# Attention, routed experts and a channel MLP on one core: where the first expert's weight pieces are made, when routing steps are queued, and dummy products in TensorE's waits

### What is the reference?

```
# 1 attention with a decaying state
for t in range(S):
    cur = einsum('bhd,bhe->bhde', u[None] * kt, vt)
    y[:, :, t] = einsum('bhd,bhde->bhe', rt, state + cur)
    state = w[None, :, :, None] * state + einsum('bhd,bhe->bhde', kt, vt)
# 2 one expert for each token; a token can keep the expert of the token in front of it
fresh_e = argmax(logits[b, s])
e = fresh_e if s == 0 or local_gate[b, s] < 0.5 else prev_e
p = exp(logits - max); p /= p.sum() + 1e-09
out[b, s] = p[e] * (relu(x[b, s] @ w1[e]) @ w2[e])
# 3 layer norm, MLP, residual
ch = relu(xn @ w_ch1) @ w_ch2 ; return x + ch
```

### Which lines change?

Nothing that is computed for the output changes, and the large products are the same. The order on each engine does.

1. **Weight pieces of expert 0.** `hi` moves one round up (rounds 5 to 10). `lo` leaves the rounds: POOL makes its two behind the 12 scatters, DVE its four behind `meta`, after a wait until all scatters have landed. SP no longer loads expert 2's weights; ACT does at the start of the first expert tile.
2. **Rounds.** ACT makes all eight `dv` activations in one go, ahead of `xTa` and `yTs`. DVE masks the scores behind `stsum` and `kT`.
3. **Routing.** In phase 0 the mask `keep` is made by ACT; DVE's scan moves from the end of round 10 to behind X in round 11; the gate value goes behind X of round 12 together with `places`. The sum of exponentials and its inverse get a helper of their own (`exp_sums`), which in phase 1 stands ahead of the wait for the expert columns.
4. **Registers.** `meta` is laid out anew, and a single load fetches ten numbers at once; SP takes its numbers in the same way.
5. **Dummy products.** 131 products of zeros (128x128, bf16, into bank 1) stand in PE's queue between the last block and the first tile: 6, 5, 14, 12, 4, 70 and 20.
6. **MLP weights.** DVE makes two of its four pieces of the first MLP matrix with the last tile's relus, the other two behind the last normalised rows; PE starts with half the pieces and waits for the rest at f = 6.

```diff
-        LATE_LO = (NT - 3, NT - 1, NT, NT + 1)
+        CH1_LO, CH1_EARLY = (2, 4, 3, 5), 2
@@ sync
-            split_done(sp, 0)
-            load_weights(sp, 2)
@@ gpsimd, attention rounds
-                if NT - B <= i < NT:
-                    split_lo(pool, 0, i - NT + B)
             for ph in range(NPH):
                 scatter(ph)
+            for c in range(POOL_CK):
+                split_lo(pool, 0, c)
@@ scalar, attention rounds
                 j = i - 1
                 if 0 <= j < NT:
...
-                    dg_times_v(j, range(H // 2))
+                    dg_times_v(j).then_inc(s_dvp, 1)
+                if i >= 2:
+                    act.wait_ge(s_xt, i - 1)
+                    act.copy(xTa[:], bank[7][:, 0:D]).then_inc(s_xc, 1)
...
+                if i == ROUTED:
+                    act.wait_ge(s_row, 1)
+                    n = PHASES[0][1] // B * P
+                    act.activation(keep[:, 0:n], bank[6][0:B, 0:n], ACT.Relu, bias=goes_on[0][0:B, 0, 1:2], scale=-1.0).then_inc(s_keep, 1)
...
-                if NT - CK <= i < NT:
-                    split_hi(act, 0, i - NT + CK)
+                if NT - CK - 1 <= i < NT - 1:
+                    split_hi(act, 0, i - NT + CK + 1)
@@ scalar, expert tiles
-                    if starts and e > 0:
+                    if starts:
                         split_done(act, e)
                         load_weights(act, e + 2)
@@ vector, behind meta
+            dve.wait_ge(s_scat, 16 * NT)
+            for c in range(POOL_CK, CK):
+                split_lo(dve, 0, c)
@@ vector, last expert tile
                                 if x >= POOL_CK:
-                                    split_lo(dve, E, x)
+                                    split_lo(dve, E, CH1_LO[x - POOL_CK])
...
                             norm(3)
-                            split_lo(dve, E, NU)
                             gain(2)
-                            split_lo(dve, E, NU + 1)
                             xn_lo(2)
                             gain(3)
                             xn_lo(3)
+                            for c in CH1_LO[CH1_EARLY:]:
+                                split_lo(dve, E, c)
@@ tensor
+            def stay_up(products):
+                for _ in range(products):
+                    pe.matmul(bank[1][:, 0:P], blank[:], blank[:], start=True, stop=True)
...
+            stay_up(14)
             code_rows(1)
+            stay_up(12)
             expert_columns(1)
+            stay_up(4)
             counts(1)
+            stay_up(70)
...
+            stay_up(20)
             pe.wait_ge(m_first, 16)
             moe_transpose()
@@ tensor, MLP
                 if g == 0:
-                    split_done(pe, E)
+                    pe.wait_ge(s_lop, POOL_CK * (E + 1))
+                    pe.wait_ge(s_lod, (CK - POOL_CK) * E + CH1_EARLY)
...
+                    if g == 0 and f == KF2 // 2:
+                        split_done(pe, E)
```

More of the change, by code:

```diff
@@ L304, in need, with load_many @@
                 eng.wait_ge(s, n)
+        def load_many(eng, a, b, most):
+            return nc.values_load_multi_w_load_instructions(
+                meta[0:1, a:b], engines=(eng.engine,), min_val=0, max_val=most,
+                skip_runtime_bounds_check_because="counts of rows that there are, and of their tiles")[1]
         def expert_regs(eng, offsets=False):
             eng.wait_ge(s_meta, 1)
-            tiles = [eng.value_load(meta[0:1, M_TILES + e:M_TILES + e + 1], min_val=1, max_val=NT) for e in range(E)]
+            said = load_many(eng, M_TILES, M_BEHIND + 1, NT + E)
+            tiles = [nc.s_assert_within(said[e], 1, NT, skip_runtime_bounds_check_because="counts rounded up to tiles, "
+                                        "at least one") for e in range(E)]
+            more = nc.s_assert_within(said[M_MORE], 0, NT, skip_runtime_bounds_check_because="one less than a number of tiles")
             before = [0]
@@ L314, in expert_regs @@
                 before.append(eng.snap(before[e] + tiles[e], min_val=0, max_val=NT + E))
-            rows = [eng.value_load(meta[0:1, M_ROWS + e:M_ROWS + e + 1], min_val=0, max_val=TOK)
-                    for e in range(E)] if offsets else None
-            behind = eng.value_load(meta[0:1, M_BEHIND:M_BEHIND + 1], min_val=0, max_val=NT + E)
-            more = eng.value_load(meta[0:1, M_MORE:M_MORE + 1], min_val=0, max_val=NT)
-            return tiles, before, rows, behind, more
+            rows = load_many(eng, M_ROWS, M_ROWS + E, TOK) if offsets else None
+            return tiles, before, rows, said[M_BEHIND], more
         def over_tiles(eng, e, tiles, more, tile):
@@ L458, in _ @@
                     sp.wait_ge(s_fill, 16 * (e + 2))
-            groups = [sp.value_load(meta[0:1, M_GROUP + g:M_GROUP + g + 1], min_val=1, max_val=NT + E)
-                      for g in range(NG)]
+            groups = [nc.s_assert_within(x, 1, NT + E, skip_runtime_bounds_check_because="a group's rows are of one expert at least")
+                      for x in load_many(sp, M_GROUP, M_GROUP + NG, NT + E)]
             for g in range(NG):
@@ L620, in _ @@
                     load_weights(act, half // 2, (half % 2,))
-                if i >= 2:
-                    act.wait_ge(s_xt, i - 1)
-                    act.copy(xTa[:], bank[7][:, 0:D]).then_inc(s_xc, 1)
                 j = i - 1
@@ L717, in _ @@
                     need(act, f_o, g * GT)
+                    if g == 0 and f == 2:
+                        split_done(act, E)
                     if g == 0 and f == CK:
@@ L868, in _ @@
                     dve.tensor_reduce(dg[b][:], rku[:].rearrange("p (h d) -> p h d", h=H), AX_X, ALU.add).then_inc(s_dg, 1)
-                if i == ROUTED[0]:
-                    carry_on(0)
-                if i == ROUTED[0] + 1:
+                if i == ROUTED + 1:
                     chosen(0)
-                if i in LATE_LO:
-                    split_lo(dve, 0, POOL_CK + LATE_LO.index(i))
-            assert len(LATE_LO) == CK - POOL_CK
+                if i == ROUTED + 2:
+                    exp_sums(0)
+                    gate(0)
+                    places(0)
             choose(1)
             carry_on(1)
+            exp_sums(1)
             chosen(1)
+            gate(1)
             places(1)
@@ L891, in _ @@
             dve.tensor_scalar(meta[:, M_MORE:M_MORE + 1], cnt[:, 4, E - 1:E], 1.0, None, ALU.subtract)
[L892 to L893 removed]
+            link(dve.tensor_copy(meta[:, M_ROWS:M_ROWS + E], cnt[:, 0, :]))
             for g in range(NG):
@@ L1134, in _ @@
                 if i == 0:
-                    for _ in range(STAY_UP):
-                        pe.matmul(bank[1][:, 0:P], blank[:], blank[:], start=True, stop=True)
+                    stay_up(24)
+                if i == NT + 1:
+                    stay_up(6)
                 if i >= 2:
```

92 lines of the change are left out of this document (50 added, 42 removed).

### Where does the old version spend its time?

How to read it: one execution, slowest core, us unless ns; L and a number is a source line. 1 busy time by engine, 2 the same in 40 slices (tenths; PEclk the granted TensorE clock), 3 DMA queues, 4 the chain that set the end, 5 groups by cost and what they waited for, 6 DMA issues and landing times.

```text
span 413.8 us, 7615 instructions
## 1 busy us (share of the span) xinstructions
PE 374.0 (90%) x2792; PEld 346.3 (84%) x2792; DVE 220.6 (53%) x412; ACT 146.5 (35%) x295; POOL 137.6 (33%) x134
## 2 busy tenths in 40 slices
PE   7799998640499999999999998999999999999993
PEld 7688886530499999999999997889998799988993
DVE  5988789754054827556374697775113651133110
ACT  1355775320072644637355372632002220033000
POOL 5899876473052350614416030301010000100010
PEclk9999999665599999999999999999999999999998
DMA  7999970068448694957825420600110000100000
GB/s 197 397 352 383 344 260 2 2 240 334 126 145 274 225 335 159 348 200 262 294 81 239 153 117 3 192 0 2 40 38 1 2 10 29 38 0 2 19 26 32
DMA packets 17018, 61.07 MB, mean 148 GB/s; under 512 B 2128, under 2 KB 9808, under 8 KB 14672
## 3 DMA queue, kind: packets, MB, share of 16 engines
q1 hardware_dynamic: 12240, 25.87, 17.9%
q10 hardware_dynamic: 2304, 26.74, 17.7%
q0 software_dynamic: 2432, 7.92, 5.0%
HBM read 49.42 MB, written 11.10 MB: 146 GB/s over the span
## 4 chain that ended last, share of the span: by engine, by line
PE 78%; DVE 10%; POOL 4%; issue 3%; DMA 2%; ACT 1%; DVEq 0%; SPq 0%; ACTq 0%; POOLq 0%
PE bank L1210 22%; PE bank L1212 22%; PE bank L1211 22%; POOL xsort L521 3%; PE bank L1131 2%; PE bank L1159 2%; PE bank L1153 2%; PE bank L1205 1%; DVE split L365 1%; PE bank L1172 1%; DMA xsort<-X,cpos 1%; PE bank L1141 1%; DVE rku L866 1%; PE bank L1183 1%; PE bank L1190 1%
## 5 line engine op out<-in xcount | busy, mean ns | idle before, releaser
L360 ACT CAST split<-raw 128x1024 fp32r<-128x1024 f32 (+1 forms) x60 | 59.2, 1004 | 0.0
L1210 PE MATMUL bank<-xT,split 128*128 128x256 f32 x192 | 55.1, 287 | 2.1 <-DVE xT L913 2.1
L602 POOL DMA_INDIRECT out<-orow,cpos x12 | 11.6, 970 | 132.7 <-DVE orow L1042 132.7
L1211 PE MATMUL bank<-xT,split 128*128 128x256 f32 x192 | 55.0, 286 | 0.0
L1212 PE MATMUL bank<-xT,split 128*128 128x256 f32 x192 | 54.9, 286 | 0.0
L365 DVE TENSOR_TENSOR split<-raw,split 128x1024 fp32r<-128x1024 f32 (+1 forms) x40 | 51.1, 1290 | 1.9 <-ACT split L360 1.7
L1210 PE MATMUL bank<-split,h2T 128*128 128x384 f32 x144 | 48.7, 338 | 0.0
L1212 PE MATMUL bank<-split,h2T 128*128 128x384 f32 x144 | 48.2, 335 | 0.0
L1211 PE MATMUL bank<-split,h2T 128*128 128x384 f32 x144 | 48.2, 335 | 0.0
L365 POOL TENSOR_TENSOR split<-raw,split 128x1024 fp32r<-128x1024 f32 (+1 forms) x20 | 45.7, 2303 | 6.3 <-ACT split L360 6.2
L721 ACT ACTIVATE h2T<-bank 128x512 fp32r<-128x512 f32 x36 | 21.5, 598 | 72.8 <-PE bank L1212 71.7
(11 more groups left out here) (163 smaller groups left out, 697.2 us busy)
## 6 DMA issues: line engine op xcount, KB each, us to landing
raw<-in_wexp ACTq DMA_DIRECT2D x14, 1536.0 KB, 9.3
tin<-in_rkT SPq DMA_DIRECT2D x12, 512.0 KB, 6.4
kr<-in_rows_kr SPq DMA_DIRECT2D x12, 384.0 KB, 8.1
raw<-in_wch ACTq DMA_DIRECT2D x2, 2304.0 KB, 9.0
xsort<-zeros SPq DMA_DIRECT2D x8, 388.0 KB, 5.8
X<-xsort SPq DMA_DIRECT2D x8, 388.0 KB, 6.6
ysort<-yrow POOLq DMA_DIRECT2D x8, 388.0 KB, 7.9
raw<-in_wexp SPq DMA_DIRECT2D x2, 1536.0 KB
```

The costliest lines, as they stand in the source:

```text
L360: act.copy(hi, src).then_inc(s_hi, 1)
L602: pool.indirect_dma_start(out=out, out_offset=bass.IndirectOffsetOnAxis(ap=cpos[:, j:j + 1], axis=0), in_=orow[j % 2][:, :], in_offset=Non ...
L1210: pe.matmul(dst, stationary[0], moving[0], start=first, stop=False)
L1211: pe.matmul(dst, stationary[0], moving[1], start=False, stop=False)
```

### How fast was the old version?

| | |
|---|---|
| time, median of 3 runs | 415.0 us (414.98 to 415.06) |
| the profiled execution's own time | 415.41 us |
| its span in the trace | 413.8 us |
| PE / PEld busy | 374.0 us (90%) / 346.3 us (84%) |
| DVE / ACT / POOL busy | 220.6 / 146.5 / 137.6 us |
| mean granted clock of PE | 0.955 |
| DMA moved | 61.07 MB |

### What did the forecast say?

PE bounds the kernel from the first expert product on; before it, a chain of waits through the last scatter. Terms -1.2 + 0.2 - 6.2 + 0 - 0.8 = -8.0 on 415.41: 407.4, as median 407.0; range 403.2 to 410.4.

### Did it help?

The kernel now needs 1.4% less time.

The changed kernel takes 409.08 us (median of 4 runs, 408.26 to 410.3), against 415.03 of the kernel before (4 runs, 414.98 to 415.64): ratio 0.9856, 95% interval 0.9823 to 0.9889, 5.95 us less. The forecast was 407.0, with a range of 403.2 to 410.4. The profiled execution of the changed kernel took 409.9 us, with a span of 408.2; two of the four runs have a span of 406.6.

A forecast was written before the change was run, and what follows sets the result against it.

The forecast's parts named there:

- prediction's own case: The prediction's main outcome for the whole kernel, 405.8 to 408.6 us around 407.0, chance 0.55.
- Opening, -1.2: Rounds 0 and 1: `kT` ahead of `sc` no longer delays `rku`; 0.9 plus 0.3 us gained, ends 0.3 and 1.6.
- Rounds 2 to 9, +0.2: Middle attention rounds: eight `dv` on ACT stay hidden; `hi` pieces may wait for weights' DMA once, costing 0 to 0.6 us.
- Rounds 10 to 13: Last attention rounds: PE's waits for DVE shrink, so phase 1's `choose` starts at 80.9 instead of 88.38, 7.5 us gained.
- Scatters, 7.2: POOL's 12 row scatters in routing: the last starts at 91.1 instead of 98.36, 7.2 us sooner.
- Landing, 2.6 to 5.17: Last scatter, start to landing: 2.6 us with idle DMA engines, up to 5.17 as before.
- The pieces as the new last link: Before the first expert product: POOL's two and DVE's four weight pieces take turns, 4.77 plus 4.7 us, and end last.
- Registers, 1.2: DVE's single load of ten numbers, behind its pieces: 1.2 us taken, bounds 0.5 and 6.7.
- First product at 104.2: First expert product, in the time of the trace of before: 104.2 against 110.37, 6.2 us gained.
- Clock, 0: PE's clock at the first expert tile: low again as before, no gain; ends -1.5 (kept) and +1.4 (raised later).
- MLP weights, -0.8: MLP start: two DVE pieces moved behind the last normalised rows; PE's 1.20 us wait falls to some 0.4.
- registers or rounds give less: Rival: numbers loaded singly cost up to 5.5 us, late clock 1.4, full DMA hides opening's gain; middle 410.0, chance 0.18.

The follow-up runs named there:

- z2: z1 with all six weight pieces of expert 0 on DVE, one ahead of the last `choose`, five behind the counts: 406.46 us, ratio 0.9776.
- z4: z2 plus 114 late small products: 70 behind the counts, 20 ahead of the first rows, 24 behind their turn: 403.6 us, ratio 0.9728.
- y1: The changed kernel with loaded counts asserted where first used, two per engine ahead of the first tile, one more per expert: 410.18 us, ratio 0.9855.
- y3: y1 without the 70 and 20 small products behind the counts, the early ones kept: 415.37 us, ratio 0.999.
- z3: y2 with the 14 small products ahead of the code rows and 12 ahead of the expert columns put back: 411.71 us, ratio 0.9909.
- x1: The changed kernel with all ten loaded counts asserted at once on each engine: 413.71 us, ratio 0.9923.
- x3: x1 without the four small products directly behind the expert columns of phase 1: 413.0 us, ratio 0.9916.
- x4: x1 with two of DVE's four weight pieces made in rounds 8 and 9: 416.38 us, ratio 0.9998.
- y4: y1 without the early 6, 5, 14, 12 and 4 small products, the 70 and 20 kept: 411.04 us, ratio 0.9895.
- x2: x1 without the 131 small products: 411.2 us, ratio 0.9871.
- y2: y1 without all 131 small products: 407.93 us, ratio 0.9834.
- z1: y2 with ACT loading expert 2's weights behind its first relu instead of at the first tile's start: 406.28 us, ratio 0.9779.

### Why was the prediction right, and where not?

The forecast gain was 8.0 us on the profiled execution, the measured one 5.5 (415.4 to 409.9); on the medians 5.95. Direction and time fell inside the range, the time 0.5 us above the prediction's own case of 405.8 to 408.6. By its terms:

- **Opening, -1.2: failed.** PE's first turn of X came at 18.05 against 18.41, and round 10 starts at 61.40 instead of 61.66. The step that failed is "I take 0.9 and 0.3": with `kT` out of the way `rku` waits 1.45 us for `ub`. The lower end, 0.3, was right, and for the kind of reason given for it, a DMA that lands late; but it is that of `ub`, not of block 1's input.
- **Rounds 2 to 9, +0.2**: no growth; the 0.26 us hold both terms. That ACT would not become the bound was right.
- **Rounds 10 to 13: the mechanism right, the instant by luck.** The waits are 0, 0.65 and 0.32 where 0, 0.8 and 0.6 were said. `choose` starts at 79.81, forecast 79.7, and the first scatter at 76.23, where 77.2 less the opening's 1.0 gives 76.2. But the opening and the rounds behind it gave 0.26 and not 1.0, so these rounds gave 8.3 us and not 7.5: two misses of some 0.8 us cancel.
- **Scatters, 7.2: failed, through the small products.** "The 6 and 5 dummies fit in the waits" looked at the time that they take, and so did the 14 and 12. They do fit. But with 26 or more of them ahead of the expert columns the signal of these comes 3.0 to 4.5 us after the product, in the change and in six variants that have them, and never more than 0.55 in the six that lack them. Of the 7.2 us, 5.0 were left at the last scatter. This was no rival of mine: I had priced an instruction by its own duration alone.
- **Landing, 2.6 to 5.17**: 2.91, near the lower end, with expert 2's weights out of the way, as argued.
- **The pieces as the new last link: right**, and what made the forecast come close. They take turns; 9.14 us from 94.34 to 103.48, forecast 9.5. z2 agrees: five in a row on DVE, with none on POOL, take 5.77 us.
- **Registers, 1.2: 0.** The load takes 1.31 us, but it is in DVE's queue beside the pieces:

```profile
L309 DVEq TENSOR_LOAD <-meta x1: 1307/1307/1307, 96.4 to 96.4; - x1
```

The value taken for the load was right, its place was not. By the Trainium skill, Runtime: NRT & Kernel Launch, Instruction fetch mechanics, with some 200 ns for each register, ten would take 2.0 us, an estimate; here ten take 1.31, and the measurement decides.
- **First product at 104.2, in real time 103.0**: 104.47, 1.5 us late. POOL's pieces start 3.1 us later than forecast (94.34 against 92.4 less 1.2), the stall above all; the registers' 1.2 us, which were never on the path, and 0.4 us in the pieces and the start take half of that back. That the time came this near owes so much to luck.
- **Clock, 0: cost 1.1.** 29 slow products in 6.14 us, 3.5 at 0.12 each, so 2.6 are lost instead of 1.5 to 1.6. The upper end, +1.4, was "raised later than before"; this is what happened. The 90 late products do raise the clock, at 90.1, but as placed they do not keep it: it falls at 97.0, between their end at 96.32 and PE's turn of the rows at 99.41. With work up to the product it is full there (z4).
- **MLP weights, -0.8**: the wait is 0.31 instead of 1.20, so 0.9.

The sum as measured, in spans: 5.9 (first product) less 1.1 (clock) plus 0.9 (MLP) is 5.7, against 413.8 - 408.2 = 5.6. Of the rivals, "registers or rounds give less" ended nearest in time (410.0), but by another mechanism: its clock and its opening came true, its registers did not.

What stays open is the mechanism of the late signal. In three kernels it ended within 0.05 us of the end of POOL's eighth scatter (86.25 and 86.28 in the change, 85.73 and 85.77 in y1, 85.97 and 85.97 in y3), in z3 0.15 ahead of it, in x1, x3 and x4 1.5 us behind it; without the small products it crosses the same scatters unhindered. One thing speaks for a shared resource behind the engines: in y4 PE's remaining small products and DVE's small steps go in the same beat:

```profile
88.93 0.22 PE L1142 MATMUL bank<-blank 128*128 128x128 bf16 x1 [0.50 <-issue]
90.34 0.22 PE L1142 MATMUL bank<-blank 128*128 128x128 bf16 x1 [1.20 <-issue]
91.05 0.23 PE L1142 MATMUL bank<-blank 128*128 128x128 bf16 x1 [0.49 <-issue]
```

```profile
88.93 0.15 DVE L920 SCALAR_TENSOR_TENSOR cnt<-cnt 1x8 f32<-1x8 f32 x1 [1.14 <-DVE meta L917]
...
90.36 0.17 DVE L926 TENSOR_TENSOR cnt<-cnt 1x1 f32<-1x1 f32 x1 [0.57 <-DVE meta L923]
91.06 0.14 DVE L927 CAST meta<-cnt 1x1 int32<-1x1 f32 x1 [0.52 <-DVE cnt L926]
```

Small products are not all of it: DVE pauses by 0.4 to 1.1 us between the same small steps in x2 and y2, which have none of the 131. In the change records of semaphore steps are missing around 83 us though the waiting steps ran, but y2, without the stall, lacks the record of the columns' step too, so that tells little.

One candidate is the recording of the execution itself, which many short instructions may load most. The Trainium skill, NOTIFIC — the notification-queue block, Interfaces, says that a full internal FIFO of the record path pushes back on the producers and can stall an engine. No run here shows that this is it: every run here was recorded, so none stands against the others. Also open is what parts the change's four runs into two at 408.3 and two near 410, and how far the 3.6 us of y3 behind its first product are a matter of where a jump falls in PE's code.

### What carries over to other kernels?

Small products that hold TensorE's clock are not free because they fit into a wait: put them where nothing waits for a signal of PE (behind the last routing product), and let them go on near to the product whose clock they are to hold. In the change 41 stood in the wrong place, and the 90 others ended too early; the 114 of z4, which stand behind the last routing product and reach to 0.6 us ahead of the first expert product, give 1.8 us by the clock. Work moved off a routing chain should be checked against everything that it will now run beside: here a GpSimd piece against one-partition steps (4 us), a VectorE piece against scatters (0.9 us each), and a 3 MB load against 0.4 MB of rows that go out 0.2 us earlier or later. Two engines that take turns at their operands are priced by the sum; the faster of them alone may be as good.

### What did the runs show of the hardware?

- A signal of a PE product came 3.0 to 4.5 us after it in seven kernels, with 26 to 37 small bf16 products in the 6 us ahead, and 0.3 to 0.55 us after it in six kernels without.
- A one-partition DVE step with two SBUF operands that starts beside a pair of GpSimd pieces ended with the pair: 3.92 and 4.78 us for 0.15. DVE's piece in the change lost 2.6 us the same way (3.79 for 1.21). The Trainium skill, SBUF — State Buffer, SBUF: two separate sides, says that of a GpSimd operation and a DVE operation with two SBUF inputs whichever starts first holds the shared ports for its whole instruction, and the other blocks. The traces agree where DVE came second (x2 and the change), with the addition that it did not get in between POOL's two pieces either; in y4 DVE's step stands 0.11 us ahead of the pair in the records (91.23 and 91.34) and ended with it all the same.
- DVE's small steps pause by 0.4 to 1.1 us near the end of the routing in x2 and y2, without small products, and in y4; in z1 and in the kernel before they do not.
- Asserting a loaded count costs some 0.25 us on an engine's queue; ten on SyncE delayed the next transfer by 2.6 us.
- Rows of 0.4 MB queued 0.2 us behind 3 MB of weights land after 11.8 us, and ahead of them within 5.7.
